# Second MoE stage of a fused fp32 kernel: a second copy buffer for the first row pair, another order of the maxima, and operand sums issued one by one

## The diff under test

- The r=0 row pair has two copy buffers, `first_rows`, that alternate from one group to the next; the second one is the memory of `decay`, which attention used. The r=0 copies of a group wait (`free_rows`) for the maxima of the group before the last one, not of the last one.
- VectorE takes the maximum with the r=0 row right after the first addition, ahead of the second addition and the other maximum.
- ScalarE's `m_high` stands between the first and the second copy of a row pair; before it stood behind the fourth. VectorE's `m_low` stands ahead of the additions (and of `store_out`).
- The four token sums of the first tile and the twelve weight sums are issued one a hidden tile; before all four of a set were issued after one tile. The order of the weight groups in memory, and which staging slot feeds which piece, change with it.

```diff
@@ -27,10 +27,12 @@
 W2COLS = 11 * GROUP
 PIECE_AT = (0, GROUP, 3 * GROUP, 5 * GROUP, 7 * GROUP, 9 * GROUP)
 PIECES = 6
-A11, A12, A22, S1, S2, S3, S4, K1, K2 = range(9)
+A11, A12, A22, K1, K2, S1, S2, OUT, _, S3, S4 = range(11)
 HI_AT = {3: (0,), 4: (1,), 5: (2,), 6: (3,), 7: (4,), 8: (5, 6), 9: (7,), 10: (8,), 11: (9,), 12: (10,), 13: (11,),
          14: (12,), 15: (13,)}
 LO_AT = {i + 1: k for i, k in HI_AT.items()}
+TOKEN_SUM_AT = {2: 0, 3: 1, 4: 2, 5: 3}
+WEIGHT_SUM_AT = {**{1 + k: (0, k) for k in range(4)}, **{8 + k: (1, k) for k in range(4)}, **{13 + k: (2, k) for k in range(3)}}
 HI_LATE, LO_LATE = {1: 14, 2: 15, 3: 16, 4: 17}, {0: 13, 1: 14, 2: 15, 3: 16, 4: 17}
 FILL = ((0, 0), (0, 1), (0, 2)), ((0, 3), (1, 0), (1, 1)), ((1, 2), (1, 3))
 QUAD = 32
...
@@ -120,7 +122,8 @@
         sums = stage_own[:]
         x_sum = k_dec.rearrange("p s b n -> p (s b n)").rearrange("p (t n) -> p t n", t=4)
         state_flat = state.rearrange("p u e -> p (u e)")
-        snaps = [state_flat[:, 0:2 * TOK].rearrange("p (h n) -> p h n", h=2), work[:, 0:2], work[:, 2:4]]
+        first_rows = (state_flat[:, 0:2 * TOK].rearrange("p (h n) -> p h n", h=2),
+                      decay.rearrange("p s b n -> p (s b n)").rearrange("p (h n) -> p h n", h=2))
         out_sb = raw[:, 0].rearrange("p a b c -> p (a b c)").rearrange("p (b n) -> p b n", b=BATCH)
 
         acc_pair, acc_last = pb("acc_pair", 2), pb("acc_last")
...
@@ -194,7 +197,7 @@
         def piece(k):
 
             n, j = k // PIECES, k % PIECES
-            source = (stage2[0][:, 0:GROUP], stage2[1], sums[:, 0:2 * GROUP], sums[:, 2 * GROUP:], stage2[2], stage2[3])[j]
+            source = (stage2[0][:, 0:GROUP], stage2[1], stage2[2], sums[:, 0:2 * GROUP], stage2[3], sums[:, 2 * GROUP:])[j]
             a = n * W2COLS + PIECE_AT[j]
             b = a + (GROUP if j == 0 else 2 * GROUP)
             if b <= TILES1 * W1COLS:
...
@@ -202,12 +205,17 @@
             return [(source[:, 0:GROUP], w_hi[:, a:a + GROUP], w_lo[:, a:a + GROUP]),
                     (source[:, GROUP:], w_more[:, 0], w_more[:, 1])], TILES1 - 1
 
-        def out_weights(f):
-
-            a = f // 2 * W2COLS + (9 + f % 2) * GROUP
-            if a + GROUP <= TILES1 * W1COLS:
-                return w_hi[:, a:a + GROUP], w_lo[:, a:a + GROUP]
-            return w_more[:, 0], w_more[:, 1]
+        def weights2(fp, group, at):
+
+            a = fp * W2COLS + group * GROUP + at.start
+            b = a + at.stop - at.start
+            if b <= TILES1 * W1COLS:
+                return w_hi[:, a:b], w_lo[:, a:b]
+            return w_more[:, 0, a - TILES1 * W1COLS:b - TILES1 * W1COLS], w_more[:, 1, a - TILES1 * W1COLS:b - TILES1 * W1COLS]
+
+        def rows(s, fp, r):
+
+            return first_rows[(s + fp) % 2] if r == 0 else work[:, 2 * r - 2:2 * r]
 
         def x_parts(s):
 
...
@@ -309,8 +317,9 @@
                     sp.wait_ge(S["qk_done"], PAIRS * STEPS)
                     sp.wait_ge(S["mid_done"], PAIRS * STEPS)
                 else:
-                    sp.wait_ge(S["blo_done"], PIECES * (n - 1) + (1, 2, 5, 6)[at])
-                    sp.wait_ge(S["sum_done"], 4 * n)
+                    sp.wait_ge(S["blo_done"], PIECES * (n - 1) + (1, 2, 3, 5)[at])
+                    if at < 2:
+                        sp.wait_ge(S["sum_done"], 4 * n)
                 sp.dma_start(stage2[at], wb[n, at]).then_inc(S[f"stage2_in{at}"], 16)
 
             for a in range(2, STEPS):
...
@@ -407,39 +416,51 @@
                 nc.gpsimd.tensor_tensor(g_lo[:, odd, at], gated[:, cols], g_hi[:, odd, at].bitcast(fp32),
                                         ALU.subtract).then_inc(S["glo_done"], 1)
 
-            def weight_sums(n):
-
-                pool.wait_ge(S["stage2_in0"], 16 * (n + 1))
-                pool.wait_ge(S["stage2_in1"], 16 * (n + 1))
+            def weight_sum(n, k):
+
+                if k == 0:
+                    pool.wait_ge(S["stage2_in0"], 16 * (n + 1))
+                    pool.wait_ge(S["stage2_in1"], 16 * (n + 1))
+                    if n == 0:
+                        low_ready(pool, TILES1 - 1)
                 if n:
-                    pool.wait_ge(S["blo_done"], PIECES * (n - 1) + 4)
-                else:
-                    low_ready(pool, TILES1 - 1)
+                    pool.wait_ge(S["blo_done"], PIECES * (n - 1) + (4 if k < 2 else 6))
                 a11, a21 = stage2[0][:, 0:GROUP], stage2[0][:, GROUP:]
                 a12, a22 = stage2[1][:, 0:GROUP], stage2[1][:, GROUP:]
                 s1, s2, s3, s4 = (sums[:, k * GROUP:(k + 1) * GROUP] for k in range(4))
-                mul(s1, a21, a22, ALU.add).then_inc(S["sum_done"], 1)
-                pool.wait_ge(S["sum_done"], 4 * n + 1)
-                mul(s2, s1, a11, ALU.subtract).then_inc(S["sum_done"], 1)
-                mul(s3, a11, a21, ALU.subtract).then_inc(S["sum_done"], 1)
-                pool.wait_ge(S["sum_done"], 4 * n + 3)
-                mul(s4, a12, s2, ALU.subtract).then_inc(S["sum_done"], 1)
-
-            def token_sums(t):
-
-                pool.wait_ge(S["x2_loaded"], 16 * t + 16)
-                if isinstance(t, int) and t == 0:
-                    pool.wait_ge(S["s_done"], UNITS * STEPS)
-                wait(pool, "b_xlo", t)
+                if k == 0:
+                    last = mul(s1, a21, a22, ALU.add)
+                if k == 1:
+                    pool.wait_ge(S["sum_done"], 4 * n + 1)
+                    last = mul(s2, s1, a11, ALU.subtract)
+                if k == 2:
+                    last = mul(s3, a11, a21, ALU.subtract)
+                if k == 3:
+                    pool.wait_ge(S["sum_done"], 4 * n + 2)
+                    last = mul(s4, a12, s2, ALU.subtract)
+                last.then_inc(S["sum_done"], 1)
+
+            def token_sum(t, k):
+
+                if k == 0:
+                    pool.wait_ge(S["x2_loaded"], 16 * t + 16)
+                    if isinstance(t, int) and t == 0:
+                        pool.wait_ge(S["s_done"], UNITS * STEPS)
+                    wait(pool, "b_xlo", t)
                 b11, b12 = x2_in[:, 0, 0:HTOK], x2_in[:, 0, HTOK:TOK]
                 b21, b22 = x2_in[:, 1, 0:HTOK], x2_in[:, 1, HTOK:TOK]
                 t1, t2, t3, t4 = (x_sum[:, k] for k in range(4))
-                mul(t1, b12, b11, ALU.subtract).then_inc(S["x_sum"], 1)
-                mul(t3, b22, b12, ALU.subtract).then_inc(S["x_sum"], 1)
-                pool.wait_ge(S["x_sum"], 4 * t + 1)
-                mul(t2, b22, t1, ALU.subtract).then_inc(S["x_sum"], 1)
-                pool.wait_ge(S["x_sum"], 4 * t + 3)
-                mul(t4, b21, t2, ALU.subtract).then_inc(S["x_sum"], 1)
+                if k == 0:
+                    last = mul(t1, b12, b11, ALU.subtract)
+                if k == 1:
+                    last = mul(t3, b22, b12, ALU.subtract)
+                if k == 2:
+                    pool.wait_ge(S["x_sum"], 4 * t + 1)
+                    last = mul(t2, b22, t1, ALU.subtract)
+                if k == 3:
+                    pool.wait_ge(S["x_sum"], 4 * t + 3)
+                    last = mul(t4, b21, t2, ALU.subtract)
+                last.then_inc(S["x_sum"], 1)
 
             pool.wait_ge(S["qka_in0"], 32)
             mul_decay(0, 0).then_inc(S["qk_pool"], 1)
...
@@ -479,14 +500,17 @@
                         mul_inverse(*group)
                     if ahead and i % BATCH == 0:
                         mul_decay(*group)
-                    if not attend and i == 1:
-                        token_sums(0)
-                    if not attend and i in (2, 7, 12):
-                        weight_sums(i // 5)
+                    if not attend:
+                        if i in TOKEN_SUM_AT:
+                            token_sum(0, TOKEN_SUM_AT[i])
+                        if i in WEIGHT_SUM_AT:
+                            weight_sum(*WEIGHT_SUM_AT[i])
             over_steps(step)
+            weight_sum(2, 3)
 
             with pool.Fori(0, STEPS - 1) as t:
-                token_sums(t + 1)
+                for k in range(4):
+                    token_sum(t + 1, k)
                 pool.wait_ge(S["o_act"], 2 * t + 2)
                 pool.wait_ge(S["o_dve"], 2 * t + 2)
                 pool.dma_start(out[t], out_sb).then_inc(S["stored"], 16)
...
@@ -650,33 +674,39 @@
                     act.wait_ge(S["y_done"], UNITS * STEPS)
                 nc.scalar.activation(hi, source, ACT.Copy).then_inc(S["b_xhi"], 1)
 
-            def snapshots(t, s, fp, r):
-
-                n, pair = 9 * t + 3 * fp + r, FPAIRS * t + fp
-                p, q = m_ps[(9 * s + 3 * fp + r) % 2]
-                front, back = slice(0, HTOK), slice(HTOK, TOK)
+            def free_rows(t, s, fp, r):
+
+                pair = FPAIRS * t + fp
                 if isinstance(t, int) and t == fp == 0:
                     if r == 0:
                         act.wait_ge(S["state_done"], 2 * UNITS * STEPS)
                     else:
```

(80 more changed lines are left out.)

## The computation

```python
def _moe2_ref(x, w1, w2, w3, w_out):      # x: 3072 x 384, w1..w3: 384 x 768, w_out: 768 x 384
    h = np.maximum(np.maximum(x @ w1, x @ w2), x @ w3)
    return (h @ w_out).astype(np.float32)

def reference(**kwargs):
    ...
    attn_out = _attn_ref(**attn_kwargs)    # a gated linear attention, 4 x 8 heads, 768 steps, head size 48
    x = attn_out as (3072, 384)
    x = _moe_ref(x=x, **moe_kwargs)        # h = x @ w_in; g = h * cos(h); g @ w_out, with 2048 hidden columns
    return _moe2_ref(x=x, **moe2_kwargs)
```

## Baseline

| what | value |
|---|---|
| time, median of three runs | 935.57 us (930.25 to 935.95) |
| the profiled execution | 937.99 us, its span 936.4 us |
| PE / PEld / DVE / ACT / POOL busy, whole span | 855.5 / 762.4 / 614.8 / 424.0 / 254.0 us |
| second block, 604 to 936 us: PE busy | 297.56 of 332 us |
| granted TensorE clock: 722 to 740, 830 to 848 us | 0.81 |
| granted clock: 668 to 686, 776 to 794 us | 0.91 |
| granted clock, all other stretches from 604 us | 1.00 |
| VectorE addition or maximum, 128x512 (L1094, L1101, L1104, L1106), mostly | 0.68 to 0.69 us |
| ScalarE copy of 128x256 (L670) | 0.39 us |
| ScalarE high part of a maximum, 128x512 (L739) | 0.62 us |
| GpSimd busy in 500:540, 540:560, 560:580, 580:600 us | 16.16, 8.22, 7.84, 9.67 us |

### Profiler output for the unedited kernel

One profiled execution on the slowest core, in us unless ns is written; L12 is line 12 of the kernel. 1 busy time (PEld: TensorE's weight loads), 2 busy tenths in 40 slices (PEclk: granted clock), 3 DMA queues, 4 the chain that ended last, 5 costly groups with the idle time before them and its releaser, 6 DMA issues.

```text
span 936.4 us, 15280 instructions
## 1 busy us (share of the span) xinstructions
PE 855.5 (91%) x5254; PEld 762.4 (81%) x5254; DVE 614.8 (66%) x1253; ACT 424.0 (45%) x911; POOL 254.0 (27%) x278
## 2 busy tenths in 40 slices
PE   4678999999999999999999898898998899979987
PEld 3677898888888888888888676688998899879987
DVE  8698898877777777777854575565455445545454
ACT  3675466444544454445444465453333333333332
POOL 6464353433143323332332544210101001010000
PEclk9898899999999999999999999999999899999999
DMA  9532113112111211122030012110010000000000
GB/s 238 141 106 39 39 40 110 39 39 64 48 39 39 64 49 37 39 64 73 13 115 1 34 35 68 45 58 35 35 35 24 11 34 34 34 34 0 1 34 35
DMA packets 13778, 47.24 MB, mean 50 GB/s; under 512 B 1968, under 2 KB 2480, under 8 KB 13712
## 3 DMA queue, kind: packets, MB, share of 16 engines
q1 hardware_dynamic: 12992, 42.47, 16.4%
q0 software_dynamic: 720, 3.93, 1.0%
HBM read 36.96 MB, written 9.44 MB: 50 GB/s over the span
## 4 chain that ended last, share of the span: by engine, by line
PE 39%; DVE 8%; POOL 2%; ACT 2%; issue 2%; DVEq 0%; ACTq 0%; POOLq 0%
PE h_ps L1258 4%; PE score L1258 4%; PE score L1260 3%; PE score L1259 3%; PE h_ps L1260 3%; PE h_ps L1259 3%; PE h_ps L1171 2%; DVE work L1104 2%; PE h_ps L1173 2%; PE h_ps L1172 2%; DVE work L1106 2%; DVE g_lo L1079 1%; DVE work L1101 1%; PE acc_pair L1240 1%; PE acc_pair L1171 1%
## 5 line engine op out<-in xcount | busy, mean ns | idle before, releaser
L400 POOL TENSOR_TENSOR work<-work 128x512 f32<-128x512 f32 x75 | 97.9, 1305 | 256.3 <-DVE work L942 256.3
L1171 PE MATMUL h_ps<-x_hi,w_hi 128*128 128x512 f32 (+1 forms) x336 | 131.4, 391 | 13.1 <-DVE work L928 10.6
L585 ACT ACTIVATE work<-work 128x512 f32<-128x512 f32 (+1 forms) x112 | 63.7, 568 | 150.6 <-POOL work L400 126.0
L1173 PE MATMUL h_ps<-x_lo,w_hi 128*128 128x512 f32 (+1 forms) x336 | 123.2, 367 | 0.0
L1172 PE MATMUL h_ps<-x_hi,w_lo 128*128 128x512 f32 (+1 forms) x336 | 123.0, 366 | 0.0
L928 DVE TENSOR_TENSOR work<-work,h_ps 128x512 f32<-128x512 f32 (+1 forms) x112 | 68.1, 608 | 77.0 <-ACT work L585 76.4
L1171 PE MATMUL acc_pair<-g_hi,w_hi 128*128 128x512 f32 (+1 forms) x224 | 83.9, 374 | 11.2 <-POOL g_lo L407 10.0
L569 ACT ACTIVATE work<-h_ps 128x512 f32<-128x512 f32 (+1 forms) x112 | 59.7, 533 | 68.8 <-PE h_ps L1173 68.1
L809 DVE RECIPROCAL inv_decay<-decay 112x128 f32<-112x128 f32 x96 | 90.2, 942 | 0.1
L1171 PEld LDWEIGHTS h_ps<-x_hi,w_hi 128*128 128x128 f32 x336 | 64.9, 193 | 24.5 <-DVE work L928 13.4
L592 ACT ACTIVATE g_hi<-work 128x512 fp32r<-128x512 f32 (+1 forms) x112 | 63.4, 566 | 41.4 <-DVE work L928 40.6
(11 more groups left out here) (196 smaller groups left out, 2382.7 us busy)
## 6 DMA issues: line engine op xcount, KB each, us to landing
raw<-qka SPq DMA_DIRECT2D x46, 288.0 KB, 4.8
v_pad<-val SPq DMA_DIRECT2D x24, 288.0 KB, 3.0
block_out<-x SPq DMA_DIRECT2D x6, 768.0 KB, 3.6
x_in<-block_out SPq DMA_DIRECT2D x6, 768.0 KB, 4.3
raw<-wb SPq DMA_DIRECT2D x12, 384.0 KB, 3.1
out<-raw POOLq DMA_DIRECT2D x5, 768.0 KB, 3.6
stage_own<-wa SPq DMA_DIRECT2D x6, 384.0 KB, 5.2
x<-wa SPq DMA_DIRECT2D x6, 384.0 KB, 4.7
```

Source lines behind the costliest of these rows:

```text
L400: nc.gpsimd.tensor_tensor(frac[:], turns[:], whole[:], ALU.subtract).then_inc(S["frac_done"], 1)
L585: nc.scalar.activation(cosine[:, cols], frac[:, cols], ACT.Sin, scale=-TURN if half else TURN).then_inc(S["cos_done"], 1)
L1171: mm(ps, w_hi[:, w_at], xh, start=first, stop=False)
L1173: return mm(ps, w_hi[:, w_at], xl, start=False, stop=final)
```

## Expected

TensorE was taken to set the pace in the second block. Terms 21 + 3 + 4 + 5 = 33 us off 935.6 us gave 903 us, 8 times in 10 between 893 and 920 us.

## Timing with the edit

The edit saved 3.8% of the run time.

The kernel after took 897.09 us (median of four runs, 893.64 to 900.18) where the kernel before took 932.91 us beside it: ratio 0.9623, 95% interval 0.9553 to 0.9692. The profiled execution took 899.22 us, its span is 897.6 us.

A forecast was written before the change was run, and what follows sets the result against it.

The forecast's parts named there:

- the second buffer, together with the new order of the work around it: Second block: 21 us from ordinary waits, 3 us beside the output store and 4 us of clock regained.
- the single sums: Last chunk of the first block: TensorE waited 10.1 us for VectorE's gate; sums issued singly give 5 us back.
- Fifteen ordinary waits: Second block, r=0 row pairs: TensorE's waits of about 1.4 us for ScalarE's first copy go, 21 us.
- the waits beside the output store: Second block: two TensorE waits of 3.9 us, where a maximum took 2.52 us; about 3 us comes back.
- The low clock: Behind the long waits: 3.4 us in each of two stretches, 1.6 us in two others; 4 us of 10 regained.
- the way to a slower kernel: Second copy behind the high part comes late, some 1.7 us in 35 row pairs; about 965 us; slower by over 1% 0.02.

## Review

### Why the prediction was right, and where its terms were off

The forecast was 903 us (893 to 920); the change brought 897.1 us, a ratio of 0.9623 (0.9553 to 0.9692). The direction, the main cause and the total were right; several terms were not, and that the total came out so near is in part luck. The prediction put the second buffer, together with the new order of the work around it, at 28 us and the single sums at 5 us. Measured apart, the buffer was worth 37.1 us, the new places of high and low part cost 12.4 us of it, and the single sums gave more than 5 us in the traces.

**The main cause is the second copy buffer for the r=0 row pair, the first of the three row pairs of a group.** With that buffer put alone into the kernel before, the kernel took 896.2 us against 933.3 us, as fast as with the whole change, and all 17 waits of TensorE for the r=0 copy (29.3 us) were gone. With the whole change but a single buffer it took 914.0 us, and 20.0 us of those waits were back. The waits were a reuse of a buffer: ScalarE's first copy of a group waited until VectorE had read the old row for the last maximum.

**Fifteen ordinary waits of 1.4 us, 21 us, were expected to go.** With the new buffer the next thing that TensorE needs is ScalarE's second copy, which now stands behind the high part of the last maximum. The prediction counted one addition and one maximum of VectorE behind the last product, and had the copy end at 3.2 us, ahead of 3.4 us of TensorE's work. That step failed. (The four times that it names, 0.7, 0.7, 0.6 and 0.4 us, also add up to 2.4 us and not to 3.2 us.) VectorE works through two additions and two maxima without a gap. An ordinary r=0 row pair of the kernel after shows it, timeline 689 to 694 us:

```profile
689.21 0.69 DVE L1133 TENSOR_TENSOR work<-work,h_ps 128x512 f32<-128x512 f32 x1 [1.21 <-PE h_ps L1296]
689.93 0.69 DVE L1136 TENSOR_TENSOR work<-work,decay 128x512 f32<-128x512 f32 x1
690.54 0.68 DVE L1139 TENSOR_TENSOR work<-work,h_ps 128x512 f32<-128x512 f32 x1
691.34 0.69 DVE L1143 TENSOR_TENSOR work<-work 128x512 f32<-128x512 f32 x1
...
692.14 0.63 ACT L771 ACTIVATE g_hi<-work 128x512 fp32r<-128x512 f32 x1 [1.23 <-DVE work L1143]
692.68 0.64 ACT L700 ACTIVATE state<-score 128x256 f32<-128x256 f32 x2
...
693.10 0.19 PEld L1294 LDWEIGHTS score<-x_sums,w_hi 128*128 128x128 f32 x1 [0.49 <-ACT state L700]
```

The last maximum ends at 692.03 us and the second copy follows the high part. From the start of the first addition to the weight load that waited for this copy it is 3.9 us (689.21 to 693.10 us), so the weight load stood 0.49 us. In all, the weight loads of the second block waited 12.5 us for r=0 copies; 34.8 us before. Of these short waits little reaches TensorE's matmuls (0.17 us here and in one more row pair, none in the others), so thirteen of the fifteen waits went all the same; the other two stand beside the output store. All r=0 waits together fell by 22.4 us (29.3 to 6.9 us), where the prediction had 24 us.

**That the waits beside the output store stay in part** was right, though the prediction reckoned with two of them, 7.8 us, and 3 us back. There are four: 1.82, 3.83, 1.82 and 3.98 us before and 1.84, 1.59, 1.57 and 1.57 us after, 4.9 us less. The reason, a last maximum stretched by GpSimd's token sums, was right too: with those sums cut to 8 of 256 columns in the kernel before, all maxima took 0.69 us, and the kernel took 924.0 us against 933.3 us. The Trainium skill, page "SBUF — State Buffer", section "SBUF: two separate sides", states that VectorE and GpSimd share a pair of SBUF ports as an exclusive lock, that a VectorE operation with two SBUF inputs takes part in it against a GpSimd operation that reads SBUF, and that the loser is blocked for the whole instruction. This case's traces agree on which operations are slowed: a maximum with both inputs in SBUF that started 0.26 us after a GpSimd sum took 2.41 us, while an addition with one input in PSUM that overlapped the first sum took its 0.68 us. The maximum stood longer than one instruction, though: it ended 0.55 us behind the third sum.

**The low clock, reckoned at 4 us regained of 10, was undersized.** The windows before show 0.91, 0.81, 0.91 and 0.81 over 18 us each, 10.1 us in all; those after show 0.91 once, 1.6 us. So 8.5 us came back. The clock had fallen behind TensorE's waits, and with the buffer alone, and no such wait, it stood at 1.00 through the second block.

**The single sums, reckoned at 5 us,** brought 5.0 us when they alone were changed (928.3 against 933.3 us; ratio 0.9945, 0.9929 to 0.9962), and TensorE's waits for the gated hidden tiles that VectorE makes in the first block fell there from 10.1 to 2.8 us. The traces show twice as much: the first block (up to ScalarE's copy of its last accumulator) ends at 606.9 to 607.8 us in the three traces with the sums issued four at a time, at 596.7 to 598.8 us in the five with single sums. Beside the waits, a lower clock went that the three show between 560 and 600 us (in the kernel before 0.91 in one 20 us window) and the five do not; the prediction counted only the waits there. Two kernels that both have the second buffer and the high and low part in their old places, one with the sums four at a time, the other with single sums and the new order of the maxima and of the weight groups, took 896.2 and 884.7 us, 11.5 us apart (beside 933.3 and 937.1 us for the kernel before). Why the sums alone brought only 5.0 us by the medians stays open.

**What the prediction left out is that parts of the change cost time once the buffer is double.** With the high and low part of a maximum put back to their old places and all else kept, the kernel took 884.7 us, 12.4 us less than the whole change; with the maxima put back into their old order instead, 891.3 us, 5.8 us less. The order of the maxima shortens nothing in an ordinary row pair, where VectorE has no gap, and beside the store it leaves as the last one the maximum that GpSimd's sums hold up for longest (2.14 to 2.41 us, in the old order 1.11 to 1.14 us). The high part waits for the last maximum, and ahead of the second copy it ties the copy, and TensorE behind it, to VectorE again, which is the tie that the second buffer had cut. The prediction named this path only as the way to a slower kernel. The step of the low part has a use with one buffer: by the order of VectorE's operations it took 0.69 us out of the chain there, and the waits were 20.0 instead of 29.3 us.

So the whole change and the buffer alone take the same time because the gain of the single sums and the cost of the reordering nearly cancel: in the traces the first block ends 9.6 us earlier with the whole change (597.3 against 606.9 us), and the second block is 12.2 us longer (300.3 against 288.1 us). Whether the old order of the maxima would gain again with the parts behind was not tried, nor was the high part moved without the low part.

### What to carry to other kernels

When a wait comes from the reuse of a buffer, a second buffer can cut it whole, as here; then look again at every reordering that was meant to shorten the same wait, because work placed between two copies ties them to the slow chain that the buffer had untied. An operation moved ahead on an engine that has no gap shortens nothing; count all operations from the first input that frees the engine, not from the last. And watch the weight loads beside the matmuls: short waits show there first.

### What the runs showed of the hardware

- Beside the output store, how long a maximum stood went with where its inputs lay. In the seven traces with whole sums, the maximum of two rows of `work` took 2.12 to 2.77 us where it met the first of GpSimd's four sums (18 times) and got through only after three sums. The maximum of a row of `work` with the r=0 row, in `state` or `decay`, took 1.09 to 1.14 us where it met the first sum (10 times), got through after that sum, and GpSimd's second sum then took 1.16 to 1.20 us instead of 0.73 us. The time from the start of the sum to that of the maximum does not decide it: 0.14 and 0.24 us here, and up to 0.54 us in both kinds. Why the place of the inputs matters is open. Two places in the kernel before, 669 to 671 and 723 to 727 us:

```profile
669.62 0.80 POOL L437 TENSOR_TENSOR k_dec<-x_in 128x256 f32<-128x256 f32 x1
669.86 1.10 DVE L1106 TENSOR_TENSOR work<-work,state 128x512 f32<-128x512 f32 x1
670.38 1.16 POOL L438 TENSOR_TENSOR k_dec<-x_in 128x256 f32<-128x256 f32 x1
...
723.91 0.74 POOL L437 TENSOR_TENSOR k_dec<-x_in 128x256 f32<-128x256 f32 x1
724.05 2.51 DVE L1104 TENSOR_TENSOR work<-work 128x512 f32<-128x512 f32 x1
724.60 0.73 POOL L438 TENSOR_TENSOR k_dec<-x_in 128x256 f32<-128x256 f32 x1
```

- After a wait of 1.84 us the window of TensorE showed a clock of 0.91, after the waits of 1.59, 1.57 and 1.57 us in the same trace 1.00. In the kernel before, the two waits of 1.82 us were also followed by 0.91. After the wait of 3.83 us there, the 2 us windows from 727 to 733 us showed a clock of 0.50, the lower of the two levels (1.2 GHz), so a wait of that length costs nearly twice its own time (3.83 us of wait and, by the 18 us window at 0.81, 3.4 us of clock).
